# Ninth block and small scores between the large scores and the product, with the ninth block in the bank of the small scores

**Profiler page.** The page is one execution under the profiler, slowest core; times in us unless marked ns, Lnnn a source line. Parts: engine busy times, 40 slices in busy tenths (PEclk is TensorE's granted clock), DMA queues, the critical chain, the costliest instruction groups (busy, mean ns, idle before and its releaser), DMA issues. The chain is left out here.

```text
span 991.4 us, 20910 instructions
## 1 busy us (share of the span) xinstructions
PE 894.2 (90%) x6896; PEld 625.5 (63%) x6896; DVE 516.5 (52%) x836; ACT 417.6 (42%) x963; POOL 213.3 (22%) x182
## 2 busy tenths in 40 slices
PE   3788888888888888888888889999999999999997
PEld 1444444444444444444444479999999999999996
DVE  2665665666666666656656644444444444444442
ACT  2555555555555555555555532222322222322222
POOL 2102111111211111121110032233333333332220
PEclk9999999999999999999999999999999999999999
DMA  7434423513533351342342011122142222422111
GB/s 175 117 83 105 106 67 77 124 48 78 123 88 83 77 124 48 77 124 73 80 96 67 1 55 64 63 63 64 56 126 63 63 64 63 128 64 63 63 42 64
DMA packets 36366, 79.57 MB, mean 80 GB/s; under 512 B 5360, under 2 KB 9456, under 8 KB 36336
## 3 DMA queue, kind: packets, MB, share of 16 engines
q1 hardware_dynamic: 33936, 74.48, 29.0%
q10 hardware_dynamic: 2400, 4.72, 1.4%
HBM read 74.46 MB, written 4.72 MB: 80 GB/s over the span
## 5 line engine op out<-in xcount | busy, mean ns | idle before, releaser
L432 DVE TENSOR_REDUCE neg_max<-s_ps 128x1 f32<-128x1152 f32 x144 | 195.5, 1358 | 20.9 <-DVEq L431 19.1
L355 ACT ACTIVATE pt<-slot_ps 128x512 f32<-128x512 f32 x144 | 86.0, 597 | 251.2 <-ACTq L354 251.2
L567 PE MATMUL pv_ps<-pt,v_f 128*64 128x256 f32 (+1 forms) x1152 | 170.1, 415 | 0.0
L581 PE MATMUL slot_ps<-ident,e_sb 64*128 64x64 f32 x2304 | 103.3, 228 | 72.3 <-PEq L576 72.3
L526 PE MATMUL s_ps<-k_f,q_f 64*128 64x512 f32 (+1 forms) x640 | 161.8, 625 | 5.0 <-PEq L537 5.0
L348 ACT ACTIVATE e_sb<-s_ps,neg_max 128x1024 f32<-128x1024 f32 x144 | 159.2, 1105 | 0.0
L581 PEld LDWEIGHTS slot_ps<-ident,e_sb 64*128 64x128 f32 x2304 | 87.6, 139 | 96.4 <-issue 96.4
L567 PEld LDWEIGHTS pv_ps<-pt,v_f 128*64 128x64 f32 x1152 | 73.8, 136 | 109.6 <-issue 81.5
L473 DVE COPY pt<-slot_ps 128x128 f32<-128x128 f32 x144 | 42.0, 292 | 174.0 <-DVEq L472 174.0
L610 PE MATMUL slot_ps<-x_hi,wi_hi 128*128 128x384 f32 x384 | 129.5, 337 | 1.1 <-PEq L606 1.1
L610 PE MATMUL slot_ps<-x_lo,wi_hi 128*128 128x384 f32 x384 | 129.5, 337 | 0.0
(11 more groups left out here) (46 smaller groups left out, 1046.4 us busy)
## 6 DMA issues: line engine op xcount, KB each, us to landing
q_raw<-in_q SPq DMA_DIRECT2D x64, 288.0 KB, 4.6
k_f<-in_k SPq DMA_DIRECT2D x64, 288.0 KB, 4.2
wi_raw<-in_w_in SPq DMA_DIRECT2D x48, 256.0 KB, 2.6
wo_raw<-in_w_out SPq DMA_DIRECT2D x48, 256.0 KB, 2.6
v_f<-in_v SPq DMA_DIRECT2D x32, 288.0 KB, 3.1
out<-pt ACTq DMA_DIRECT2D x6, 768.0 KB, 4.9
k_end<-in_k SPq DMA_DIRECT2D x64, 32.0 KB, 4.0
alpha_sb<-in_alpha SPq DMA_DIRECT2D x1, 8.0 KB, 4.7
```

Of the source, the lines that this page charges most:

```text
L355: nc.scalar.activation(pt_half(t, 0), half_columns(slot_ps[0][:, :]), ACT.Copy).then_inc(slot_free[0], 1)
L432: nc.vector.tensor_reduce(out=neg_max[:, b:b + 1], in_=s_ps[:, S_AT[b]:S_AT[b] + NKEY], op=ALU.max, axis=AX_X, negate=True).then_inc(max_r ...
L567: ins = nc.tensor.matmul(pv_ps[h * D:(h + 1) * D, 0:n], v_f[2 * g + h][:, a, :], pt[:, a, at:at + n], start=(a == 0), stop=(a == KT - 1))
L581: ins = nc.tensor.transpose(slot_ps[i][:, a * HALF:(a + 1) * HALF], e_sb[rows, at:at + P], ident[rows, rows])
```

**Starting point.**

| what | value |
|---|---|
| median of 3 runs | 993.85 us (993.22 to 993.98) |
| profiled execution | 994.09 us, its span 991.4 us |
| PE busy | 894.2 us (90%) |
| DVE, ACT, POOL busy | 516.5, 417.6, 213.3 us |
| granted TensorE clock over the span | 0.998 |
| nine steps, from the transposes at 302.34 us to those at 337.36 us | 35.02 us |
| ScalarE copy of slot 0 (L355), mean of one | 597 ns |
| product with 256 columns, eight matmuls in a run (L567) | 1.08 us |

**Task.**

```python
# q, k, v: (4, 8, 1152, 64)
q_pool = q.reshape(B, H, S // 2, 2, D).mean(axis=3)               # 576 queries a head
scores = (1 / sqrt(D)) * q_pool @ k.transpose(0, 1, 3, 2)         # 576 x 1152
scores = scores - scores.max(axis=-1, keepdims=True)
attn = exp(scores)
attn = attn / (attn.sum(axis=-1, keepdims=True) + 1e-9)
x = (attn @ v) -> tokens x 512                                    # 2304 x 512
h = x @ w_in                                                      # 2304 x 2048
out = (maximum(h, 0) + alpha * minimum(h, 0)) @ w_out             # 2304 x 512
```

**Change tried.** On TensorE, the ninth block of tile `s` and the small scores of tile `s + 2` now come right after the large scores, ahead of the product. The ninth block goes to free columns of bank 2, instead of slot 1, and has a semaphore `ninth_free` of its own. One semaphore, `bank2_ready`, is raised after the small scores and stands for both. VectorE takes the row maximum of tile `s + 2` at the end of step `s`, after the copy of the ninth block, instead of that of tile `s + 1` at the start. The scalings of the product (`scale`) move one step later, to the start of steps 0 and 5. ScalarE does `exponential_cut(s + 1)` ahead of its copy of slot 0.

```diff
-        NINTH = slot_ps[1][:, 0:P]
+        NINTH = s_ps[:, 2 * BANK + P:2 * BANK + 2 * P]
...
             def step(s, pair, left=2):                      # ScalarE
                 t, g = s % TILES, s // TILES % 2
+                if left > 0:
+                    exponential_cut(s + 1)
                 act.wait_ge(tr_ready[0], 1).then_inc(tr_ready[0], -1)
                 nc.scalar.activation(pt_half(t, 0), half_columns(slot_ps[0][:, :]), ACT.Copy).then_inc(slot_free[0], 1)
                 if left > 0:
-                    exponential_cut(s + 1)
                     exponential(s + 1)
...
                 dve.wait_ge(s_ready, 2).then_inc(s_ready, -2)          # row_max
-                dve.wait_ge(s_end_ready, 1).then_inc(s_end_ready, -1)
...
             def step(s, pair, left=2):                      # VectorE
                 t, g = s % TILES, s // TILES % 2
-                if left > 0:
-                    row_max(s + 1)
+                if t == 0 and pair is not None:
+                    dve.wait_ge(x_sb_free, 1).then_inc(x_sb_free, -1)
+                    scale(0)
+                if t == 5 and pair is not None:
+                    scale(1)
+                    dve.sem_inc(v_free[1 - g], 1)
                 dve.wait_ge(tr_ready[1], 1).then_inc(tr_ready[1], -1)
                 nc.vector.tensor_copy(pt_half(t, 1), half_columns(slot_ps[1][:, :])).then_inc(slot_free[1], 1)
...
-                if t == 4 and s >= TILES:
-                    scale(1)
-                    dve.sem_inc(v_free[1 - g], 1)
-                if t == 8:
-                    dve.wait_ge(x_sb_free, 1).then_inc(x_sb_free, -1)
-                    scale(0)
-                dve.wait_ge(ninth_ready, 1).then_inc(ninth_ready, -1)
-                nc.vector.tensor_copy(pt_ninth(t), ninth_columns(t)).then_inc(slot_free[1], 1)
+
+                dve.wait_ge(bank2_ready, 1).then_inc(bank2_ready, -1)
+                nc.vector.tensor_copy(pt_ninth(t), ninth_columns(t)).then_inc(ninth_free, 1)
+                if left > 1:
+                    row_max(s + 2)
...
                     for ins in big_scores(s + 2):           # TensorE
                         ins.then_inc(s_ready, 1)
+
+                pe.wait_ge(ninth_free, 1).then_inc(ninth_free, -1)
+                if left > 0:
+                    pe.wait_ge(exp_cut_done, 1).then_inc(exp_cut_done, -1)
+                ins = transposed(s, 2 * CH, NINTH)
+                if left > 1:
+                    ins = small_scores(s + 2)
+                ins.then_inc(bank2_ready, 1)
                 group, tiles = PRODUCT[t]
                 if group == 0 or pair is not None:
...
                     product(group, g if group == 0 else 1 - g, tiles)
-
-                pe.wait_ge(slot_free[1], 1).then_inc(slot_free[1], -1)
-                transposed(s, 2 * CH, NINTH).then_inc(ninth_ready, 1)
-                if left > 0:
-                    pe.wait_ge(exp_cut_done, 1).then_inc(exp_cut_done, -1)
-                if left > 1:
-                    small_scores(s + 2).then_inc(s_end_ready, 1)
```

More of the change, by code:

```diff
@@ L134, in build @@
         tr_ready = [sem(f"tr{i}_ready") for i in range(2)]
-        ninth_ready = sem("ninth_ready")
-        s_end_ready = sem("s_end_ready")
+        bank2_ready = sem("bank2_ready")
+        ninth_free = sem("ninth_free")
         slot_free = [sem(f"slot{i}_free") for i in range(2)]
@@ L493, in _ @@
                 dve.sem_inc(slot_free[i], 1)
+            dve.sem_inc(ninth_free, 1)
             dve.sem_inc(pv_free, 1)
-            row_max(0)
+            for s in range(2):
+                dve.wait_ge(bank2_ready, 1).then_inc(bank2_ready, -1)
+                row_max(s)
             over_steps(dve, step)
             dve.wait_ge(alpha_in, 16).then_inc(alpha_in, -16)
+            dve.wait_ge(x_sb_free, 1).then_inc(x_sb_free, -1)
+            scale(0)
             for n in range(PASSES):
@@ L634, in _ @@
             begin_scores(0)
-            small_scores(0).then_inc(s_end_ready, 1)
+            small_scores(0).then_inc(bank2_ready, 1)
             for ins in big_scores(0):
@@ L641, in _ @@
             pe.wait_ge(exp_cut_done, 1).then_inc(exp_cut_done, -1)
-            small_scores(1).then_inc(s_end_ready, 1)
+            small_scores(1).then_inc(bank2_ready, 1)
             over_steps(pe, step)
```

**Forecast.** TensorE was taken to stay the limit in most steps. From 994 us, 71 of closed gaps came off, 8 for rings and 9 for longer waits were added: 940 us, range 926 to 966.

**After the run.** New time over old: 0.9373, so faster.

The changed kernel took 931.25 us (930.92 to 932.26) against 993.8 us (993.22 to 993.98) before. The ratio is 0.9373, with a 95% interval of 0.9357 to 0.939. The saving is 62.6 us.

What follows compares the result with a forecast made beforehand.

Steps and rivals of the forecast that it cites:

- the recorded gaps: TensorE idle ahead of the transposes until VectorE has copied the ninth block: 0.49 us a step, 71 us in 144 steps, can close.
- The ring: Small scores, copy, row maximum, ScalarE's work, transposes two steps on: binds only in the lightest steps, 8 us in all.
- The whole ring: From a step's start over small scores, VectorE and ScalarE to the start two steps on: 6.24 us, 3.12 a step.
- the second allowance: Waits that come out a little longer than before: 9 us added to the forecast time.
- The slots are free long before: With the product running during VectorE's ninth-block copy, slots free up early, so TensorE's gaps of 71 us can close.
- The way to the other side: Hand-overs stretch the long ring past two old steps (7.78 us), to 8.0: about 1010 us; chance of slower 0.05.

**Why the prediction was right in the main and where it missed.**

**Main cause of the outcome.** Before, TensorE ended each step with the ninth block and the small scores and then stood until VectorE had copied the ninth block, about 0.49 us in each of 144 steps. In the new order the product, 0.65 to 1.84 us of TensorE's work, stands between the small scores and the next transposes, and VectorE's copy runs beside it. The idle time ahead of the transposes fell to 0.073 us a step, which is 60 us where 62.6 us were gained. With TensorE's order alone put back the kernel took 1037.8 us against 931.25. Part of that is ScalarE's new order, which is bad for the old order of TensorE: with it put back too, the kernel took 978.85 us, the best that any run with the old order of TensorE reached. The new bank for the ninth block, alone in the old kernel, gave 14.5 of the 62.6 us. So the other 48 us were had only with the new order of TensorE.

**The gaps and their sum.** The prediction took the recorded gaps, 71 us, as what could be won. The trace after shows all but some 10.5 us (0.073 x 144) of them closed. This step held.

**What stays.** It left 8 us for a ring that runs from a step's small scores over VectorE and ScalarE to the transposes two steps on, and 9 us more for waits that come out longer. The ring is real. The prediction had it bind in the lightest steps, with the short product. It does so in the step with the shortest product (0.26 us) and also in the one ahead of it (0.35 us), whose product is not short: about 10 us in all. The whole ring was estimated at 6.24 us. It measured 6.48 us from 309.75 to 316.23, and 6.68 us in the ring before, where the small scores of a tile made of two heads end 2.36 us into the step instead of 2.17. In the sum, 0.51 us were left for the copy of the ninth block and all hand-overs, and these took 0.92 us, of which the hand-over from the large exponential to the transposes alone is 0.45. Shorter work of ScalarE than assumed gave 0.2 us back, so the estimate is closer than its terms.

The mis-sized term is the second allowance, 9 us: nothing of that size came. 17 us left against 10.5 explains 6.5 of the 8.75 us between 940 and 931.25. The other 2 us weren't traced. They lie among effects that the sum didn't have and that work against each other: TensorE's busy time was 6.9 us lower, and the first nine steps gained 0.8 us where later ones gained 4.1, with TensorE at a granted clock of 0.50 from 24 to 27 us.

**"The slots are free long before", so the gaps can close.** This was true with the whole change, but the prediction gave the closing to the order alone and priced none of what the order needs. That these parts were all in the change is why the time still came out in the range. The runs show three conditions, each of them necessary for the full gain:

- ScalarE must do the small exponential ahead of its copy, since TensorE's ninth block and small scores wait for it earlier in the step. With its order alone put back TensorE stood up to 0.30 us ahead of every ninth block, and the kernel took 964.7 us.
- The ninth block must be out of slot 1. Put back there, it waits for VectorE's copy of the slot's half, up to 0.88 us: 967.47 us. The new bank has its own price, the wait for the small exponential, as that one reads bank 2. The Trainium skill, in "PSUM — Partial Sum Buffer", section "PSUM bank collisions raise a hardware error", says that two engines on one bank and the same partitions collide even at different addresses, and that PSUM is to be guarded by bank. No run here shows a collision; what the guard can cost is the 0.30 us of the point above.
- The scalings must move a step on. They wait for the product, which now ends a step, and VectorE would hold the ninth block and the maximum back behind them. With them alone in their old place the kernel took 992.98 us, and the whole gain was gone. Waits of 1.75 and 1.48 us in nine steps are 52 us of it; longer gaps ahead of the transposes are most of the rest.

The parts don't add. The new bank alone gave 14.5 us (979.27), later scalings on top of it nothing (978.85), and ScalarE's new order on top of both cost 59 us (1037.8), though under TensorE's new order it gave 33.5 (964.7 to 931.25).

**The way to the other side.** The prediction named a ring stretched past two old steps, by a row maximum that "now comes after the ninth copy" and by the small exponential ahead of the copy. The first half was misread: VectorE's order of ninth copy and maximum is the same before and after, as the old step's last copy was followed directly by the next step's maximum. The second half is a true danger of the parts: with the old order of TensorE the early exponential took the kernel from 978.85 to 1037.8 us. With the new order the ring came to 6.68 us, well below the 8.0 us that this rival needed.

**What to carry to other kernels.**

When the limiting engine stops for a hand-over at the end of each step, look for independent work of its own that can stand between what it hands over and what it needs back, and let the other engines work beside that. Then go through the in-order programs of the other engines: what waits for the moved work (here the scalings), and what the limiting engine needs less soon (here ScalarE's copy), must not stand ahead of what it needs next. Test such parts together as well as alone, since here one of them gained 33.5 us or lost 59 us depending on another.

**What the runs showed of the hardware.**

The hand-over to TensorE wasn't the same everywhere. After the small exponential's read-out it took 0.15 us (306.77 to 306.92, with ScalarE's order put back). After that of the large exponential, it took 0.44 us in the changed kernel (312.83 to 313.27), where TensorE's program has three waits in a row, of which this is the first. In the kernel before, the same three waits stand ahead of the transposes, but there the last of them is the one that ends last, and the hand-over took 0.15 us (337.21 to 337.36). That the waits behind it cost the difference fits these numbers, but it is a guess that no run tested. The Trainium skill, "Perfetto Trace Analysis", section "Per-engine timelines", says that an instruction's recorded end comes before its semaphore is seen by the other engines. The 0.12 to 0.16 us between the end of one engine's row and the next engine's start agree with that, and 0.44 is well beyond them.

With the scalings alone put back TensorE's clock also fell for short stretches. These are the granted clock and busy times in three stretches of that kernel (us; PE, PEld, DVE, ACT, POOL; clock; DMA share; GB/s):

```profile
300.00:335.00 35.00, 30.36 (x309) 15.97 (x305) 22.16 (x35) 19.68 (x49) 5.68 (x6) 1.00 0.37 88
335.00:338.60 3.60, 3.33 (x23) 1.85 (x23) 1.31 (x2) 2.15 (x5) 1.95 (x2) 0.56 0.00 0
338.60:350.00 11.40, 10.79 (x113) 5.65 (x112) 6.98 (x11) 6.62 (x16) 0.00 (x0) 0.99 0.00 0
```

Shortly after TensorE had stood 1.75 us and then 0.34 us, it ran near the lower of its two levels, 1.2 GHz (0.56 of full speed over this stretch), and the large scores at 336.03 took 2.08 us instead of 1.08. The Trainium skill, "TensorE: Matmul & The Clock Gate", Part 1, says that activity is what releases the throttle. The trace agrees so far that the low stretch came behind idle time and ended while TensorE was busy. But the wait of 1.75 us stands once in every nine steps, 11 times between 60 and 460 us, and the clock fell behind two of them only, at about 195 and 335 us. Which of these waits is followed by a fall stays open. The mean clock over the execution was 0.994, and 0.998 in the changed kernel, so this is a small part of the 62 us, but a wait of TensorE can cost more than its own length.
